# Two products back to back, then all transposes, in a two-layer expert kernel

**Profiler page.** The page is one execution under the profiler, slowest core; times in us unless marked ns, Lnnn a source line. Parts: engine busy times, 40 slices in busy tenths (PEclk is TensorE's granted clock), DMA queues, the critical chain, the costliest instruction groups (busy, mean ns, idle before and its releaser), DMA issues. The chain is left out here.

```text
span 1448.4 us, 35152 instructions
## 1 busy us (share of the span) xinstructions
PE 1406.9 (97%) x10822; PEld 1201.7 (83%) x10822; DVE 773.3 (53%) x1395; ACT 595.5 (41%) x1044; POOL 514.5 (36%) x574
## 2 busy tenths in 40 slices
PE   7999999999899999999999999789999999999997
PEld 6999999999778888888888888668888888888886
DVE  4888888898865233244533234556223454344352
ACT  5888887888414222232422223313112233223231
POOL 3445554555542323332432333542222222222221
PEclk9999999999999999999999999899999999999999
DMA  5544444448344111133322122443211442343211
GB/s 131 121 109 104 113 102 106 109 121 227 108 161 161 38 37 46 41 93 88 116 83 38 45 40 93 98 146 129 77 45 49 148 161 95 104 152 103 95 43 36
DMA packets 180856, 141.67 MB, mean 98 GB/s; under 512 B 131131, under 2 KB 149947, under 8 KB 180160
## 3 DMA queue, kind: packets, MB, share of 16 engines
q1 hardware_dynamic: 156976, 92.43, 22.5%
q0 software_dynamic: 19936, 46.42, 11.4%
q10 hardware_dynamic: 3760, 0.33, 0.2%
HBM read 105.92 MB, written 32.67 MB: 96 GB/s over the span
## 5 line engine op out<-in xcount | busy, mean ns | idle before, releaser
L1774 PE MATMUL bank<-wts,hh 128*128 (+1 forms) x1280 | 326.8, 397 | 1.3 <-ACT hh L882 1.0
L1774 PEld LDWEIGHTS bank<-wts,hh 128*128 128x128 f32 x1280 | 235.1, 189 | 55.0 <-issue 9.2
L1757 PE MATMUL bank<-wts,xh 128*128 (+1 forms) x640 | 260.8, 407 | 10.9 <-issue 6.6
L882 ACT ACTIVATE hh<-bank 128x512 fp32r<-128x512 f32 x160 | 87.0, 595 | 428.5 <-PE bank L1804 428.4
L1759 PE MATMUL bank<-wts,xl 128*128 (+1 forms) x640 | 253.0, 395 | 0.0
L1758 PE MATMUL bank<-wts,xh 128*128 (+1 forms) x640 | 252.1, 394 | 0.0
L1382 DVE TENSOR_SCALAR ys<-bank,pair 128x512 f32<-128x512 f32 x80 | 60.0, 751 | 288.1 <-PE bank L1774 288.0
L1774 PE MATMUL bank<-wts,hl 128*128 (+1 forms) x640 | 171.8, 390 | 0.0
L1372 DVE TENSOR_SCALAR hid<-bank 128x512 f32<-128x512 f32 x80 | 55.2, 690 | 205.7 <-PE bank L1759 205.2
L661 POOL DMA_INDIRECT out<-ys,pair x40 | 40.6, 1016 | 324.2 <-DVE ys L1382 296.4
L661 POOL DMA_INDIRECT x_tokens<-ys,pair x43 | 43.7, 1016 | 315.5 <-DVE ys L1382 301.7
(11 more groups left out here) (297 smaller groups left out, 2335.8 us busy)
## 6 DMA issues: line engine op xcount, KB each, us to landing
raw<-in_moe_w SPq DMA_DIRECT2D x52, 1024.0 KB, 7.8
ks<-in_k SPq DMA_DIRECT2D x64, 128.0 KB, 3.0
qs<-in_q SPq DMA_DIRECT2D x64, 128.0 KB, 3.7
vs<-in_v SPq DMA_DIRECT2D x64, 128.0 KB
x_tokens<-xo SPq DMA_DIRECT2D x32, 256.0 KB, 2.7
wts<-raw POOLq DMA_DIRECT2D x4, 1024.0 KB, 9.3
xin<-x_tokens,pair POOLq DMA_INDIRECT x86, 4.2
bins<-pair,idx POOLq DMA_INDIRECT x83, 4.0
```

Source lines behind the costliest of these rows:

```text
L882: eng.activation(hh[:, half * 4:half * 4 + 4, :].rearrange("p a n -> p (a n)"), src[:, :], ACT.Copy).then_inc(s_hh, 1)
L1757: eng.matmul(dst[:, :], xh[:, c, :], wh, start=c == 0, stop=False)
L1774: last = eng.matmul(b_y[:, :], h_[:, c, :], wts[:, bass.ds(p_, 1), s_, at:at + D], start=c + m + s_ == 0, stop=c + m == FC)
```

**Old kernel.**

- median of three runs: 1446.77 us
- the profiled execution: 1450.22 us, span 1448.4 us
- TensorE matmuls busy: 1406.9 us, 97% of the span
- TensorE weight loads busy: 1201.7 us, 83%
- VectorE, ScalarE, GpSimd busy: 53%, 41%, 36%
- L1757, xh with the rounded weights: 640 matmuls, 8 in a tile: 80 tiles have work
- L1774, second product with hh and hl: 1280 and 640 matmuls
- stretch 1150.79 to 1163.08 us, one step of layer 2: 12.29 us, TensorE busy 12.29 us, granted clock 1.00
- stretch 702.07 to 714.81 us, one step of layer 1: 12.74 us, TensorE busy 12.74 us, granted clock 1.00
- stretch 900 to 1000 us, with the turn from layer 1 to layer 2: TensorE busy 85.13 us, granted clock 0.91

**Reference program.**

```python
attn_out = _attn_ref(q, k, v, w_phi)              # 8 x 8 x 576 x 64
x = attn_out.transpose(0, 2, 1, 3).reshape(4608, 512)
x = _moe_ref(x, ...)                              # layer 1
return _moe2_ref(x, ...)                          # layer 2

def _moe2_ref(x, w_gate, w_output_gate, w1, w2):  # layer 1 has a modality bias and no output gate
    logits = x @ w_gate                           # 8 experts
    e_idx = np.argmax(logits, axis=1)
    ...
    for e in range(E):
        mask = e_idx == e
        h = np.maximum(x[mask] @ w1[e], 0.0)      # first product, 512 -> 1024
        ye = h @ w2[e]                            # second product, 1024 -> 512
        out[mask] = gate_w[mask, None] * eom[mask, e, None] * ye
```

**Patch.** TensorE's step becomes: first product of tile n, the router's product of a finished pair, second product of tile n-1, and then all transposes together: x of tile n+1, the hidden values of tile n, the router's sum, and y of tile n-1 (it was n-2). The first product takes the eight matmuls of a half with xh first and then the four with xl, and waits for xh at its start and for xl between them. ScalarE and VectorE do the same work in the new order. The cut diff (the branches for tiles that may be empty are moved in the same way):

```diff
--- before
+++ after
@@ ScalarE, step n of the loop
                 if now and sure(n):
                     relu_half(n)
-                    if group_end:
-                        copy_yt(n - 2)
-                    round_x(n + 1)
...
+                if n - 3 in ends[:-1]:
+                    route_exp2(ends.index(n - 3))
+                if ends_group(n - 2):
+                    copy_products((n - 2) // R)
+                if now and sure(n):
+                    round_x(n + 1)
+                    round_hidden(n)
...
-                if group_end:
-                    copy_products((n - 2) // R)
-                elif prev2 and sure(n - 2):
-                    copy_yt(n - 2)
...
+                if prev and sure(n - 1):
+                    copy_yt(n - 1)
...
-                if now and sure(n):
-                    round_hidden(n)
...
                 split(n, turns)
@@ VectorE, step n of the loop
                 if now and sure(n):
                     relu_half(n)
                     if n == TILES + 2:
                         plan(1)
-                    low_x(n + 1)
-                    if n == 0:
-                        read_ranks(B - 1)
-                        locate(B - 1)
-                        gates(B - 1, s_idx1)
...
                 if prev and sure(n - 1):
                     scale_y(n - 1)
...
                 if now and sure(n):
+                    low_x(n + 1)
+                    if n == 0:
+                        read_ranks(B - 1)
+                        locate(B - 1)
+                        gates(B - 1, s_idx1)
...
                     low_hidden(n)
@@ -1748,15 +1744,17 @@
             used_reg = [ctx.enter_context(eng.register(f"used{r}")) for r in range(3)]
             more_reg = ctx.enter_context(eng.register("more_pe"))
 
-            def first_product(p_, between=None):
+            def first_product(p_, n, between=None):
 
                 for half, (dst, done) in enumerate(((b_ha, s_ha), (b_hb, s_hb))):
-                    for c in range(DC):
-                        at = c * F + half * F // 2
-                        wh, wl = (wts[:, bass.ds(p_, 1), m, at:at + F // 2] for m in range(2))
-                        eng.matmul(dst[:, :], xh[:, c, :], wh, start=c == 0, stop=False)
-                        eng.matmul(dst[:, :], xh[:, c, :], wl, start=False, stop=False)
-                        last = eng.matmul(dst[:, :], xl[:, c, :], wh, start=False, stop=c == DC - 1)
+                    for part, x_ in enumerate((xh, xl)):
+                        if half == 0 and part == 1 and n != TILES:
+                            eng.wait_ge(s_xl, n + 1)
+                        for c in range(DC):
+                            at = c * F + half * F // 2
+                            for m in range(2 - part):
+                                last = eng.matmul(dst[:, :], x_[:, c, :], wts[:, bass.ds(p_, 1), m, at:at + F // 2],
+                                                  start=c + part + m == 0, stop=c + part == DC)
                     last.then_inc(done, 1)
                     if half == 0 and between:
                         between()
@@ -1779,12 +1777,12 @@
                 if n == TILES:
                     eng.wait_ge(s_x2, 1)
                 else:
-                    eng.wait_ge(s_xl, n + 1)
+                    eng.wait_ge(s_xh, n + 1)
                 if n:
                     eng.wait_ge(s_rb, n)
                 eng.wait_ge(s_low[PPS // 2 - 1], need_of[n])
                 eng.sem_inc(s_pe, 1)
-                first_product(place_in[n], between)
+                first_product(place_in[n], n, between)
 
             def second_of(n):
                 if n:
@@ -1855,6 +1853,7 @@
             for n in range(2 * TILES + 3):
                 L, t = place_of(n)
                 now, prev, prev2 = n < 2 * TILES, 2 * TILES > n - 1 >= 0, TILES > n - 2 >= 0
+                routed = TILES > n - 1 >= 0
                 if now and L == 0 and t < SOON:
                     need_of[n], place_in[n] = 1, 0
                 elif now:
@@ -1868,53 +1867,25 @@
                 if n == SURE + G:
                     eng.load(more_reg, used[0][0:1, t:t + 1])
                     more = eng.snap(more_reg)
-                group_end = ends_group(n - 2)
-                if group_end and not sure(n):
-                    y_transposed(n - 2)
-                if now and sure(n) and group_end:
-                    first_of(n, lambda: y_transposed(n - 2))
-                    x_transposed(n + 1)
-                elif now and sure(n):
+                if now and sure(n):
                     first_of(n, {TILES: lambda: rank2(GROUPS - 2), TILES + 2: last_rank}.get(n))
-                    x_transposed(n + 1)
                     if n == 0:
                         rank1(B - 1)
                 elif now:
                     with eng.If(use[n] != 0):
                         first_of(n)
-                        if not last_of(n):
-                            x_transposed(n + 1)
                     with eng.Else():
                         eng.wait_ge(s_ha, n)
                         eng.sem_inc(s_ha, 1)
                         eng.wait_ge(s_hb, n)
                         eng.sem_inc(s_hb, 1)
-                        if n == SURE + G:
-                            x_transposed(n + 1, TILES)
-                        elif not last_of(n):
-                            eng.wait_ge(s_tx, n + 1)
-                            eng.sem_inc(s_tx, 1)
-                    if n == TILES - 1:
-                        with eng.If(more != 0):
-                            x_transposed(n + 1)
-                        with eng.Else():
-                            eng.wait_ge(s_tx, n + 1)
-                            eng.sem_inc(s_tx, 1)
                 if n == TILES:
                     ranked = GROUPS - 1
                 if n - 3 in ends[:-2]:
                     ranked = ends.index(n - 3) + 1
                     rank2(ranked - 1)
-                if group_end:
+                if ends_group(n - 2):
                     router_product((n - 2) // R)
-                elif prev2 and sure(n - 2):
-                    y_transposed(n - 2)
-                elif prev2:
-                    with eng.If(use[n - 2] != 0):
-                        y_transposed(n - 2)
-                    with eng.Else():
-                        eng.wait_ge(s_ty, n - 2)
-                        eng.sem_inc(s_ty, 1)
                 if prev and sure(n - 1):
                     second_of(n - 1)
                 elif prev:
@@ -1923,24 +1894,44 @@
                     with eng.Else():
                         eng.wait_ge(s_tile, n)
                         eng.sem_inc(s_tile, 1)
-                if group_end:
+                if now and sure(n):
+                    x_transposed(n + 1)
+                    hidden_transposed(n)
+                elif now:
+                    with eng.If(use[n] != 0):
+                        if not last_of(n):
+                            x_transposed(n + 1)
+                        hidden_transposed(n)
+                    with eng.Else():
+                        if n == SURE + G:
+                            x_transposed(n + 1, TILES)
+                        elif not last_of(n):
+                            eng.wait_ge(s_tx, n + 1)
+                            eng.sem_inc(s_tx, 1)
+                        eng.wait_ge(s_th, 2 * n)
+                        eng.sem_inc(s_th, 2)
+                    if n == TILES - 1:
+                        with eng.If(more != 0):
+                            x_transposed(n + 1)
+                        with eng.Else():
+                            eng.wait_ge(s_tx, n + 1)
+                            eng.sem_inc(s_tx, 1)
+                if ends_group(n - 2):
                     router_sum((n - 2) // R, ranked)
-                elif prev2 and sure(n - 2):
-                    pass
-                elif prev2:
+                elif prev2 and not sure(n - 2):
                     with eng.If(use[n - 2] != 0):
                         router(n - 2, ranked)
                     with eng.Else():
                         eng.wait_ge(s_lg, n - 2)
                         eng.sem_inc(s_lg, 1)
-                if now and sure(n):
-                    hidden_transposed(n)
-                elif now:
-                    with eng.If(use[n] != 0):
-                        hidden_transposed(n)
+                if routed and sure(n - 1):
+                    y_transposed(n - 1)
+                elif routed:
+                    with eng.If(use[n - 1] != 0):
+                        y_transposed(n - 1)
                     with eng.Else():
-                        eng.wait_ge(s_th, 2 * n)
-                        eng.sem_inc(s_th, 2)
+                        eng.wait_ge(s_ty, n - 1)
+                        eng.sem_inc(s_ty, 1)
 
 
 # ---- launch: one core ----
```

(68 more changed lines are left out.)

**Predicted.** TensorE was taken to bound the expert steps, its matmuls filling them at full clock. The terms summed as 1446.8 - 9.6 + 6 - 5 - 1 = about 1437 us, taken as 1438 us, range 1431 to 1446 us.

**Effect.** Change in run time: +4.1%.

The changed kernel takes 1506.65 us (median of four runs, 1504.62 to 1507.78) against 1446.98 us for the kernel before in the same comparison. The ratio is 1.041, with a 95% interval of 1.0392 to 1.0428. The change makes the kernel 59.7 us slower.

The account below looks back on a forecast made before the run.

Parts of the forecast that it names:

- one such return less in each of 80 tiles: TensorE, from transposes to products: one return less per tile, about 0.12 us each, 9.6 us saved over 80 tiles.
- a wait of 0.1 to 0.2 us for xh: Layer 2, before the next first product: TensorE waits this long each step, 4 to 8 us over some 40 steps.
- the transposes of y were said to cover the wait for xh: Layer 1: y's transposes add 0.35 us, covering that wait; ys is ready in time, 0.95 us after the products end.
- a gain of 5 us: Turn of the layers: a second product of 5.57 us stands ahead of the 4.58 us gather wait and covers it.
- The wait for xh instead of xl: Turn of the layers: waiting for xh rather than xl gives perhaps another 1 us.
- The strongest way to the other side: Stalls for xh restart at 0.4 us, not 0.15, y late in layer 1, gather wait only moves: about 1452 us; slower 0.08.

**Why the prediction was wrong.**

The prediction was 1438 us in a range of 1431 to 1446; the kernel takes 1506.65 us. The direction was wrong.

The main cause: TensorE has a sequencer that loads registers, computes addresses, sends signals and gives the matmuls out, and it was no longer ahead of its engine. The new order puts two waits on results of the moment (y of the tile just multiplied, in layer 1; xh of the next tile) shortly ahead of the first product. The sequencer stands at them, and its own work for the next product then lies open: 1.8 us behind the wait for y and 0.57 us behind the wait for xh. That it is this and not the reordered matmuls or the data is shown by five runs. With the new order inside the first product alone the kernel took 1445.52 us, 2 us less than before. With two register loads moved ahead of the wait, and every wait kept, 39.4 of the 59.7 us came back, all of it from layer 1 and the turn between the layers. With the transposes of x between the products again, layer 2 steps went from 12.87 to 12.31 us. With the signal at the head of the product moved ahead of the wait for xh, layer 2 steps went to 12.73 us. The other 0.42 us behind that wait were not taken out by a run; in the trace the address arithmetic stands in them. And one wait for y at the end of each step, where TensorE needs no y, added to the kernel before, made the steps about 2 us longer and the whole 1615 us.

Step by step:

- The first eight matmuls after transposes took 0.12 us longer than the same eight later, and one such return less in each of 80 tiles was to save 9.6 us. In layer 2 that mechanism was right: the 48 matmuls of a step take 11.01 instead of 11.14 us, 0.13 us less. For layer 1 no run took it apart.
- In layer 2 a wait of 0.1 to 0.2 us for xh was forecast, on the ground that xh is there 1.24 us after the first transpose of x and TensorE is ready at 1.15 us. xh came as forecast, 1.24 us after it. The step that failed is the end of that chain: it was taken that the first product starts as soon as its data is there. It starts 0.57 us later. A step grew by 0.58 us on the mean, so 20.2 us over the last 35 steps, where 4 to 8 us were priced.
- In layer 1 the transposes of y were said to cover the wait for xh, and ys to be there in time. ys was there in time as data (701.16 us, transposes at 701.52). But the wait for it holds the sequencer, with two register loads of 0.30 us each and the arithmetic between them behind it. This was left out altogether: it was the largest term. Layer 1 lost 29.6 us over its first 35 steps, 0.85 us a step net of what the new order saves, where the forecast had a gain of 0.12.
- At the turn of the layers a gain of 5 us was forecast, because a second product would cover the 4.58 us wait for a gather. That wait is still 3.1 us after the change, only a third less. In the last steps of layer 1, whose tiles may be empty and whose branches need registers too, waits of 2.80 and 2.88 us came in. The stretch with the turn took 153.0 instead of 142.5 us. With the two loads ahead it took 141.0 us. How the rest divides was not isolated.
- The wait for xh instead of xl was to bring about 1 us at the turn. With this part of the change alone the kernel took 1445.52 us, ratio 0.9986, some 2 us less. The size was near by luck, for the place was another: the very first expert product starts 3.4 us earlier, and the stretch with the turn kept its length, 142.8 against 142.5 us.
- The strongest way to the other side named stalls of 0.4 us at xh from a restart of the weight loads, and a late y in layer 1, at 1452 us. It had the right places, but 5 us for them where nearly 60 came, and not the cause: y came in time as data, and what stood behind both waits was the sequencer's own work.

The rows for this stood in the trace before. The sequencer's instructions for the sampled first product of layer 1 start 2.6 us ahead of it (699.5 for 702.07), and the idle time that they cost was zero only because nothing that they followed was fresh. The groups of TensorE show no such instruction, because register, branch and signal instructions don't count as busy. The Trainium skill, in "Perfetto Trace Analysis", section "Per-instruction lifecycle: what the profiler-reported window actually captures", says that a TensorE instruction is pushed into a wait queue and that the sequencer can then fetch the next one. This case's trace shows less freedom than that: with y's transposes waiting, the register load behind them started at 701.2 us, 0.06 us after ys was ready, and in none of the first 35 steps of layer 1 before it. The measurement decides. Whether one waiting weight load held the sequencer or the instructions queued behind it did is not shown.

**What to carry to other kernels.**

In a kernel whose engine is full, ask for each wait not only when its data comes but what the sequencer must still do behind it: register loads, addresses, signals. Put these ahead of the fresh waits, and keep a stretch of already issued work longer than that tail between a fresh wait and the next block. Batching all transposes saved 0.13 us a step in returns and put two fresh waits next to the block that depends on the sequencer most, at 0.6 to 0.9 us a step.

**What the runs showed of the hardware.**

- Two register loads from on-chip memory with the arithmetic between them took the sequencer about 1 us (701.2 to 702.2 us), of which 0.30 us each are the loads themselves. From a wait that was over to the first weight load of a product with a computed address it was 0.57 us (1155.71 to 1156.28), 0.42 us with the signal ahead of the wait (1150.98 to 1151.40), and 1.8 us with the loads behind it as well (701.16 to 703.00).
- Where the sequencer waited for the y of the second product just made and had both loads behind that wait, in the changed kernel, with the transposes of x between the products, and with the wait added to the kernel before, it was 2.79, 2.76 and 2.72 us from the first transposes behind the second product to the next first product, in three kernels that had 1.9, 1.7 and 1.0 us of transposes to do in that time (modelled ends).
- The granted clock stayed at 1.00, its full 2.4 GHz, through the sampled steps with their gaps of 0.3 to 0.9 us. With the added wait and its gap of 1.7 us in each step, most steps of layer 2 kept a clock of 0.99 to 1.00 at 14.2 to 14.4 us, and five showed 0.89 to 0.90 and took 16.0 to 16.6 us.
